# Long-range keys joined to the neighbouring keys, softmax sums taken from a column of ones, and constant matmuls at the start, in a fused attention and mixer kernel

## The edit

- The 8 global keys stand behind the 96 neighbouring keys, and both are transposed together, for all 128 queries, and multiplied in one product of 104 rows. The host lays the values out so: each tile comes with a second block of 96 earlier and 8 global rows. The separate path for the global keys is gone.
- Each head's values get a 65th column of ones, so that the product also gives the sum. ScalarE's exponential no longer sums. A tile's output is taken in two halves of four heads, each in its own bank.
- A batch's first tile works on its own 128 keys alone, with a bias that is the larger of the local and the global one.
- GpSimd makes the query remainders of the first tile too. ScalarE builds the bias of six heads, VectorE that of two (four and four before).
- Before all else TensorE multiplies a block of ones nine times, 512 columns each; the result is not used.

```diff
 KW = P + G
+VD = D + 1
+HALF_H = H // 2
 WIN = 2 * P + G
+WARM = 9
 OWN = P + G
 REACH = 96
 MAX_LOCAL = REACH + 1
 UNSEEN = P - REACH
-PT_HEAD = REACH + P
+SEEN = REACH + G
+PT_HEAD = 2 * P
...
-        vt = sb("vt", [P, 3, DM], F32, attn_mem)
-        vg = sb("vg", [P, DM], F32, attn_mem)
+        vt = sb("vt", [P, 2, 2, H * VD], F32, attn_mem)
         bias = sb("bias", [P, H, WIN], BF16, attn_mem)
         gbias = sb("gbias", [P, H, 3, G], BF16, attn_mem)
+        own_bias = sb("own_bias", [P, H, G], BF16, attn_mem)
         scores = sb("scores", [P, 2, 2, WIN], F32, attn_mem)
         probsT = sb("probsT", [P, 2, 2 * PT_HEAD], F32, attn_mem)
-        gprobs = sb("gprobs", [P, 2, 2, H, G], F32, attn_mem)
-        gprobsT = sb("gprobsT", [P, P], F32R, attn_mem)
         nmax = sb("nmax", [P, 2, H], F32, attn_mem)
-        psum = sb("psum", [P, 2, H], F32, attn_mem)
-        rinv = sb("rinv", [P, H], F32, attn_mem)
+        rinv = sb("rinv", [P, 2, HALF_H], F32, attn_mem)
...
-                if n >= 3:
-                    sp.wait_ge(o_ready, n - 1)
-                sp.dma_start(vt[:, n % 3], v[b, t]).then_inc(v_in[n % 3], 16)
-                if t == 0:
-                    if b:
-                        sp.wait_ge(vg_lo, b)
-                    sp.dma_start(vg[:, :], v_first[b]).then_inc(vg_in, 16)
+                if n >= 2:
+                    sp.wait_ge(pv_done, PAIRS * (n - 1))
+                blocks = slice(0, 2 if t else 1)
+                sp.dma_start(vt[:, n % 2, blocks], v[b, t, :, blocks]).then_inc(v_in[n % 2], 16)
...
+            def queries_lo(m):
+                n, p = divmod(m, PAIRS)
+                heads = slice(2 * p, 2 * p + 2)
+                pool.wait_ge(q_hi, m + 1)
+                pool.tensor_tensor(q_split[D:P, n % 2, heads], q_in[D:P, n % 2, heads],
+                                   q_split[D:P, n % 2, heads].bitcast(F32), ALU.subtract).then_inc(q_lo, 1)
+                pool.wait_ge(q_lo, m + 1)
+
+            pool.wait_ge(ident_ready, 1)
+            pool.wait_ge(slopes_ready, H)
+            for m in range(PAIRS):
+                queries_lo(m)
 
             pool.wait_ge(counts_ready, 1)
             ng, nl = cf[:, 0:1], cf[:, 2:3]
-            pool.wait_ge(gbias_ready, 1)
-            pool.memset(probs[:, :, :, 0:UNSEEN], 0.0).then_inc(unseen_ready, 1)
...
+                queries_lo(m + PAIRS)
+                if m == 0:
+                    pool.wait_ge(s_ready, 1)
...
-                first = 0 if m // PAIRS % T else REACH
-                src = PT_BANK[m % 2][:, 0:2 * PT_HEAD].rearrange("p (e c) -> p e c", e=2)[:, :, first:]
+                first = 0 if m // PAIRS % T else P
                 dst = probsT[:, m % 2].rearrange("p (e c) -> p e c", e=2)[:, :, first:]
+                src = PT_BANK[m % 2][:, :].rearrange("p (e c) -> p e c", e=2)[:, :, first:]
                 act.activation(dst, src, ACT.Copy).then_inc(pT_taken, 1)
...
-            def global_probsT(n):
-                act.wait_ge(gT_ready, n + 1)
-                if n >= 1:
-                    act.wait_ge(o_ready, n)
-                act.activation(gprobsT[:, :], O_BANK[(n + 1) % 2][:, 0:P],
-                               ACT.Copy).then_inc(gT_taken, 1)
-
-            def global_values_hi(b):
-                act.wait_ge(vg_in, 16 * (b + 1))
-                if b:
-                    act.wait_ge(o_ready, b * T)
-                act.activation(vg_split[:, 0], vg[:, :], ACT.Copy).then_inc(vg_hi, 1)
...
-            for h in range(H // 2, H):
+            for h in range(2, H):
...
-                    first = UNSEEN if n % T else P
+                    first = UNSEEN if n % T else OWN
                     for e in range(2):
                         act.wait_ge(ttr_done, 2 * m + e + 1)
                         h = 2 * p + e
                         if n >= 2:
                             act.wait_ge(pT_ready, m - 2 * PAIRS + 1)
-                            act.wait_ge(gathered, n - 1)
                         act.activation(probs[:, n % 2, h, first:], scores[:, m % 2, e, first:], ACT.Exp,
-                                       bias=nmax[:, n % 2, h:h + 1], scale=-1.0,
-                                       accum_out=psum[:, n % 2, h:h + 1]).then_inc(exp_done, 1)
+                                       bias=nmax[:, n % 2, h:h + 1], scale=-1.0).then_inc(exp_done, 1)
...
+            dve.memset(w_at(TOK1, 0, 0, 512).bitcast(F32), 1.0).then_inc(ones_ready, 1)
...
-            def gather(n):
-                dve.wait_ge(exp_done, 2 * PAIRS * (n + 1))
-                if n >= 2:
-                    dve.wait_ge(gT_ready, n - 1)
-                dve.tensor_copy(gprobs[:, n % 2], probs[:, n % 2, :, P:OWN].unsqueeze(1).to_broadcast(
-                    [P, 2, H, G])).then_inc(gathered, 1)
-
-            def invert_sums(n):
-                link(dve.tensor_scalar(rinv[:, :], psum[:, n % 2], 1.0e-9, None, ALU.add))
-                link(dve.reciprocal(rinv[:, :], rinv[:, :]))
-
-            def take_x(n):
-                b, t = divmod(n, T)
-                dve.wait_ge(o_ready, n + 1)
-                dve.tensor_tensor(act_raw[:, b, t * DM:(t + 1) * DM].rearrange("p (h d) -> p h d", h=H),
-                                  O_BANK[n % 2][:, :].rearrange("p (h d) -> p h d", h=H),
-                                  rinv[:, :].unsqueeze(2).to_broadcast([P, H, D]),
+            def weighed(q):
+                return O_BANK[q % 2][:, 0:HALF_H * VD].rearrange("p (h d) -> p h d", h=HALF_H)
+
+            def read_sums(q):
+                dve.wait_ge(pv_done, 2 * (q + 1))
+                if q >= 2:
+                    dve.wait_ge(x_done, q - 1)
+                dve.tensor_scalar(rinv[:, q % 2].unsqueeze(2), weighed(q)[:, :, D:], 1.0e-9, None,
+                                  ALU.add).then_inc(sums_ready, 1)
+
+            def invert_sums(q):
+                dve.wait_ge(sums_ready, q + 1)
+                dve.reciprocal(rinv[:, q % 2], rinv[:, q % 2]).then_inc(rinv_ready, 1)
+
+            def take_x(q):
+                b, half = divmod(q, 2 * T)
+                dve.wait_ge(rinv_ready, q + 1)
+                dve.tensor_tensor(act_raw[:, b, half * HALF_H * D:(half + 1) * HALF_H * D].rearrange(
+                                      "p (h d) -> p h d", h=HALF_H),
+                                  weighed(q)[:, :, 0:D],
+                                  rinv[:, q % 2].unsqueeze(2).to_broadcast([P, HALF_H, D]),
                                   ALU.mult).then_inc(x_done, 1)
-
-            def global_probsT_lo(n):
-                dve.wait_ge(gT_taken, n + 1)
-                dve.tensor_tensor(gprobsT[D:P, :], O_BANK[(n + 1) % 2][D:P, 0:P],
-                                  gprobsT[D:P, :].bitcast(F32), ALU.subtract).then_inc(gT_lo, 1)
-
-            def global_values_lo(b):
-                dve.wait_ge(vg_hi, b + 1)
-                dve.tensor_tensor(vg_split[:, 1], vg[:, :], vg_split[:, 0].bitcast(F32),
-                                  ALU.subtract).then_inc(vg_lo, 1)
...
-                heads = slice(2 * p, 2 * p + 2)
-                dve.wait_ge(q_hi, p + 1)
-                dve.tensor_tensor(q_split[D:P, 0, heads], q_in[D:P, 0, heads],
-                                  q_split[D:P, 0, heads].bitcast(F32), ALU.subtract).then_inc(q_lo, 1)
 
             split_first(0)
-            for h in range(H // 2):
+            for h in range(2):
                 dve.tensor_scalar(bias[:, h, :], c_base, SLOPES[h], None, ALU.mult).then_inc(bias_ready, 1)
             build_global_bias()
-            split_first(1)
+            dve.wait_ge(bias_ready, H)
+            link(dve.tensor_copy(own_bias[:, :, :], bias[:, :, OWN:OWN + G]))
             for m in range(STEPS):
                 n, p = divmod(m, PAIRS)
                 if m == 2 * PAIRS:
@@ -842,10 +815,15 @@
                     if n:
                         dve.wait_ge(ttr_done, 2 * m)
                     else:
-                        dve.wait_ge(bias_ready, H)
                         dve.wait_ge(gbias_ready, 1)
-                    link(dve.tensor_copy(bias[:, :, P:OWN], gbias[:, :, n % T, :]))
-                first = UNSEEN if n % T else P
+                    if n % T == 0:
+                        link(dve.tensor_tensor(bias[:, :, OWN:OWN + G], own_bias[:, :, :], gbias[:, :, 0, :],
+                                               ALU.max))
+                    else:
+                        if n % T == 1:
+                            dve.tensor_copy(bias[:, :, OWN:OWN + G], own_bias[:, :, :])
+                        link(dve.tensor_copy(bias[:, :, P:OWN], gbias[:, :, n % T, :]))
+                first = UNSEEN if n % T else OWN
                 for e in range(2):
                     h = 2 * p + e
                     dve.wait_ge(s_ready, 2 * m + e + 1)
@@ -856,31 +834,31 @@
                                              in1=bias[:, h, first:], scale=-SCALE, scalar=-MASKED,
                                              op0=ALU.add, op1=ALU.min,
```

(150 more changed lines are left out.)

18 lines of the change are left out of this document (3 added, 15 removed).

## The program it belongs to

```python
B, H, S, D = 2, 8, 768, 64            # n_global = 8, n_local = 96
scores = q @ k.T / sqrt(D)            # per batch and head
rel = pos[:, None] - pos[None, :]
is_global = pos[None, :] < n_global
is_local = (rel >= 0) & (rel < n_local)
dist = where(is_global & ~is_local, n_local, abs(rel))
scores = where(is_global | is_local, scores - slopes[h] * dist, -1e9)
a = softmax(scores); a = a / (a.sum() + 1e-9)
x = (a @ v)                           # as B, S, H*D

# first mixer: x is 768 x 512 per batch
u = x + (relu(x.T @ w_tok1) @ w_tok2).T
x = u + relu(u @ w_ch1) @ w_ch2
# second mixer
t = x @ w_theta
u = x + w_tok_r @ (x * cos(t)) + w_tok_i @ (x * sin(t))
out = u + relu(u @ w_ch)
```

## Where the time went without the edit

| | before |
|---|---|
| median of the timed runs | 526.08 us |
| the profiled execution's own time | 526.17 us |
| its span | 524.4 us |
| TensorE (PE) busy | 506.5 us, 97% |
| TensorE weight loads (PEld) busy | 471.5 us, 90% |
| VectorE (DVE) busy | 267.0 us, 51% |
| ScalarE (ACT) busy | 181.3 us, 35% |
| GpSimd (POOL) busy | 139.9 us, 27% |

### Its profile

The page is one execution under the profiler, slowest core; times in us unless marked ns, Lnnn a source line. Parts: engine busy times, 40 slices in busy tenths (PEclk is TensorE's granted clock), DMA queues, the critical chain, the costliest instruction groups (busy, mean ns, idle before and its releaser), DMA issues.

```text
span 524.4 us, 8204 instructions
## 1 busy us (share of the span) xinstructions
PE 506.5 (97%) x3060; PEld 471.5 (90%) x3060; DVE 267.0 (51%) x671; ACT 181.3 (35%) x466; POOL 139.9 (27%) x129
## 2 busy tenths in 40 slices
PE   2999899999999999999999999999999999999997
PEld 2899789978999999988999999998888899888897
DVE  6999999645111321146211234337766574664452
ACT  4899899733111111122111133522232230321120
POOL 3556556159960000002200013550220130000040
PEclk9999999999999999999999999999999999999999
DMA  7755453405430000000300003230000011000002
GB/s 265 266 187 177 175 187 124 142 2 180 135 128 0 1 1 0 1 0 2 121 1 1 0 1 120 89 112 1 1 1 1 0 63 61 0 1 0 1 30 91
DMA packets 9257, 35.02 MB, mean 67 GB/s; under 512 B 1152, under 2 KB 3200, under 8 KB 7808
## 3 DMA queue, kind: packets, MB, share of 16 engines
q1 hardware_dynamic: 9216, 34.48, 19.2%
HBM read 31.33 MB, written 3.15 MB: 66 GB/s over the span
## 4 chain that ended last, share of the span: by engine, by line
PE 88%; DVE 6%; issue 3%; ACT 2%; DMA 1%; DVEq 0%; ACTq 0%
PE bank L270 70%; PE bank L1332 6%; PE bank L1115 5%; PE bank L1080 3%; PE bank L1096 2%; DVE scores L854 1%; PE bank L1188 1%; DVE wsplit L769 1%; PE bank L1215 1%; DVE wsplit L780 1%; ACT probs L624 1%; PE bank L1143 1%; ACT probsT L578 1%; DMA counts<-both_counts 1%; DVE bias L847 0%
## 5 line engine op out<-in xcount | busy, mean ns | idle before, releaser
L270 PE MATMUL bank<-hid,wsplit 128*128 128x384 f32 (+1 forms) x648 | 126.4, 344 | 0.1
L270 PEld LDWEIGHTS bank<-hid,wsplit 128*128 128x128 f32 x648 | 113.3, 188 | 3.9 <-issue 0.7
L270 PE MATMUL bank<-split,wsplit 128*128 128x384 f32 x576 | 108.1, 337 | 0.0
L270 PE MATMUL bank<-wsplit,zs 128*128 128x512 f32 (+1 forms) x576 | 104.1, 340 | 0.0
L270 PEld LDWEIGHTS bank<-wsplit,zs 128*128 128x128 f32 x576 | 89.1, 188 | 13.3
L270 PEld LDWEIGHTS bank<-split,wsplit 128*128 128x128 f32 x576 | 100.3, 188 | 0.0
L989 DVE SCALAR_TENSOR_TENSOR hid<-bank,hid 128x384 fp32r<-128x384 f32 x48 | 26.7, 557 | 140.4 <-ACT hid L703 140.4
L556 POOL TENSOR_TENSOR wsplit<-wraw,wsplit 128x1536 fp32r<-128x1536 f32 (+1 forms) x18 | 58.6, 3261 | 75.3 <-ACT wsplit L664 74.4
L703 ACT ACTIVATE hid<-bank 128x384 fp32r<-128x384 f32 x48 | 23.6, 491 | 144.0 <-PE bank L270 144.0
L555 POOL CAST wsplit<-wraw 128x1536 fp32r<-128x1536 f32 (+1 forms) x12 | 15.9, 1324 | 129.2 <-PE bank L270 123.1
L624 ACT ACTIVATE probs<-scores,nmax 128x232 f32<-128x232 f32 (+1 forms) x96 | 44.7, 467 | 10.5 <-DVE nmax L854 9.9
(11 more groups left out here) (103 smaller groups left out, 534.4 us busy)
## 6 DMA issues: line engine op xcount, KB each, us to landing
wraw<-weights SPq DMA_DIRECT2D x16, 768.0 KB, 4.0
qk_raw<-qk SPq DMA_DIRECT2D x11, 1056.0 KB, 4.9
vt<-v SPq DMA_DIRECT2D x12, 256.0 KB, 3.3
out<-act_raw SPq DMA_DIRECT2D x16, 192.0 KB, 1.9
wraw<-weights SPq DMA_DIRECT2D x4, 512.0 KB, 3.4
qk_raw<-qk SPq DMA_DIRECT2D x1, 792.0 KB, 5.2
vg<-v_first SPq DMA_DIRECT2D x2, 256.0 KB, 5.4
qk_raw<-qk SPq DMA_DIRECT2D x1, 264.0 KB, 3.5
```

Of the source, the lines that this page charges most:

```text
L270: mm = pe.matmul(dst, lhs(a), rhs(c), start=first and i == 0, stop=last and i == 2, skip_group_check=True)
```

## Measured

New time over old: 0.9906, so faster.

| | before | after |
|---|---|---|
| median of the timed runs | 526.12 us (526.02 to 526.67, 4 runs) | 521.65 us (519.84 to 521.93, 4 runs) |
| ratio | | 0.9906, 95% interval 0.9894 to 0.9919 |
| the profiled execution's own time | 526.17 us | 521.93 us |
| its span | 524.4 us | 520.1 us |
| TensorE busy | 506.5 us | 508.2 us, 98% |

The account below looks back on a forecast made before the run. No engine alone was taken to bind the attention stage; the chain hops between VectorE, ScalarE and TensorE. Gains of 4.5 (steady part) + 1 (clock) + 1 (VectorE's first steps) + 1 (last tile) = 7.5 us gave 518.5 us, range 514.5 to 522.5.

Parts of the forecast that it names:

- 7.9 us that TensorE would lose: Attention stage, 20 to 104 us: TensorE loses the two 512-column products, 7.9 us, but gets somewhat wider transposes.
- The other terms: Outside the steady part: 1 us from the higher clock, 1 us from VectorE's first steps, 1 us from the last tile.
- the steady part: Attention, 20 to 104 us: VectorE saves 2 to 3 us net and waits less; 4.5 us gained in all.
- VectorE has the least room: Mid-attention: VectorE, busy 19.04 of 20 us, has the least room, though no engine alone binds the stage.
- 0.8 us had been estimated: Attention output tiles: each half estimated at 0.8 us, against 1.2 us a whole tile before; some 5 us more.
- The start: 2 us forecast: First attention steps: 1 us from the higher clock and 1 us from work leaving VectorE.
- the higher clock: Start, until about 22 us: nine constant matmuls bring some 1.5 us if the clock holds; counted as 1 us.
- the work taken off VectorE: First steps: two bias builds and the 0.42 us query remainders leave VectorE, 1 us gained.
- late remainders from GpSimd: Each tile: remainders and doubled value loads arrive late, VectorE's halves become the one limit; about 528 us; slower 0.03.
- The end: 1 us forecast: Attention's last tile: it loses a round of transposing and multiplying, 1 us gained.
- What the stage gains should reach the end whole: Behind attention, which ends at 106.4 us: TensorE works without a pause, nothing is touched, so no gain is lost.

## Looking back

### Why the prediction was right in total, and which of its terms were not

The time was forecast at 518.5 us, range 514.5 to 522.5, and came out at 521.65 us. The main cause of the gain was named rightly. The attention stage before the change was bound by no engine alone: TensorE waited for VectorE and ScalarE in turn. The change took work and hops from those two and left TensorE's about as it was, 1.77 us in every step of two heads before and after. From the seventh step's scores to the end of the last ones the stage fell from 78.7 to 73.7 us. These 5.0 us are the main cause of the measured 4.5 us, and the forecast for this part was 4.5 us. Over the stretch from the eleventh step's scores on, which is free of the start, the gain is 4.5 us (70.1 to 65.6 us). One reading under the forecast did not hold: it listed 7.9 us that TensorE would lose with the two wide products for each tile. TensorE got as much back in wider transposes and in products of 104 rows for all 128 queries, so none of the gain came from there.

The other terms were too high by 2.2 us, and a loss of 1.6 us was not in the sum. That the time still lay in the range is due to the steady part and to a range of 8 us, not to these terms.

**Which engine it was taken from.** Both. All sizes here are of the same stretch, from the eleventh step's scores to the last. With ScalarE's summing alone put back into the changed kernel it grew by 1.8 us (of which up to 0.6 us is a wait for a load) and the kernel took 523.38 us; with VectorE's gather and a copy of 64x128 alone put back it grew by 1.4 us (521.86 us). Taken out of the kernel before, the sums alone gave 1.2 us, the whole path of the global keys alone 1.1 us, and the two together 3.2 us of the 4.5. So none is the gain by itself, and together they give more than their sum. That VectorE has the least room was right, and it stayed right: it was busy 19.4 of 20 us in mid-stage even without the global path. In the changed kernel it reads, inverts and scales each half of a tile's output in 743 ns, where 0.8 us had been estimated.

**The start: 2 us forecast, 0.2 us measured.** Two terms failed there. The first was the higher clock, counted at 1 us under the condition that it holds through the sparse first steps. It does not: in the profiled execution the nine products made the first four score products short (0.63 instead of 1.09 us), then TensorE waited 3.3 us and the low clock was back from 11 to about 23 us, as before the change. With two constant products in place of nine the time was 521.58 us against 521.57 us beside it: they brought nothing. The second was 1 us for the work taken off VectorE. Its first score reduction did start 1.3 us sooner (8.82 instead of 10.09 us), but the second step's scores began at 10.62 instead of 9.99 us. For one thing GpSimd needs 0.80 us for a remainder that VectorE makes in 0.42 us. For another, the change has VectorE round the second step's operands behind its first score reduction, so that GpSimd can begin only at 9.68 us; before, VectorE had them rounded at 9.1 us. The prediction had named late remainders from GpSimd as the way to a slower kernel; that was right in kind, but it costs only the gain of this term.

The worth of the clock at the start was real, only not reached by this edit. With constant products also in the pauses behind the first five steps' scores, all of those ran at the high clock and the kernel took 519.20 us in the median, 2.4 us less than the changed one beside it. Not all of that is a shorter start: the last scores began 0.9 and 1.4 us before those of the two profiles of the changed kernel, and only 0.2 us before those of a profile in which the clock happened to rise early. The rest of the difference is that fewer of its executions lay at the upper level: one in four, against four in six.

**The end: 1 us forecast, 0.6 us measured,** from the last scores to the first mixer product. A mis-sized term and no more: one round of transposing and multiplying went, but two halves are now read, inverted and scaled one after the other behind the last value product.

**What the prediction did not have.** "What the stage gains should reach the end whole" is the sentence that failed. The stage ended 5.7 us sooner and the kernel only 4.3 us in span, because in the profiled execution the first 12 products of the mixer ran at TensorE's low clock: 4.61 instead of 3.04 us, 1.6 us given back. It does not happen in all executions. Of ten timed runs of the changed kernel three took 519.4 to 519.8 us and seven 521.5 to 522.5 us. The two profiled ones (521.93 and 522.47 us) show the low clock there, and two more of the seven have the same mean clock as these, 0.984. The other three of the seven have a mean clock of 0.987 to 1.000, which by the profiles means no drop at that place. So the drop and its price are shown, but it is not all that parts the two levels, which are 2.1 us apart. The times of the kernel before, 525.8 to 527.0 us over all runs, show no gap of this size.

What makes the clock fall there is not shown. The pause of 0.93 us ahead of the mixer is not enough: it was 0.91 us before the change and 0.93 us with ScalarE's sums put back, both without a drop in the profile. With constant products in that pause none of ten executions shows a drop by its mean clock, against four of ten without them, so the pause seems to have a part in it. Still, with those products alone the times spread from 519.39 to 522.39 us.

Two other things vary from execution to execution. The clock rises before 21 us in some profiles and at 22 to 23 us in others, by the length of equal score products, which moves the rest of the stage by 0.7 to 1.2 us. And in the profiles of four versions with the joined keys VectorE waited 0.7 to 1.5 us for a load of keys and queries, and 0.2 and 0.3 us in two without them (not at all in the profiles of the two kernels compared). The value loads are twice as large now, 520 KB instead of 256 KB, in the same queue. That they delay the others was not tested by itself. With the first steps filled, eleven of twelve executions took 518.9 to 519.4 us, so the spread is bound up with the start; which of these things puts an execution at the upper level without a drop stays open.

Sum of what was measured: 0.2 + 5.0 + 0.6 - 1.6 = 4.2 us, and 4.3 us in span.

### What to carry to other kernels

Where three engines are each busy nine tenths of a stage, read the chain: the stage gains until the engine with the steadiest work is alone in it, and no single removal is worth the whole. Constant products are worth what the clock is worth only if they bridge the pauses up to where the work becomes dense; here a burst ahead of a 3.3 us pause was lost. When a stage gets shorter, look at the clock of the first products behind it before counting the gain as the end's. When equal executions fall into levels, compare level with level: here two medians differed by 2.4 us where the profiles account for 0.2 to 1.4 us. A stretch of the stage that lies behind the uneven start measures the edit with less noise than the whole time does.

The best version that keeps the general path is the one with constant products in the first steps and before the mixer: 519.09 us, ratio 0.9863 (0.9846 to 0.9879) to the kernel before. It is not told apart from the one with the first steps alone by its time (519.20 us), but it had no drop in any of four executions.

### What the runs showed of the hardware that was not expected

- TensorE's clock fell behind a pause of only 0.93 us: granted 1.00 up to 101 us, 0.50 from 101 to 104 us, 1.00 from 105 us on, with TensorE busy all through from 101 us on. With the same pause it kept 1.00 in the profile with ScalarE's sums put back (12 products in 3.07 us). It costs 1.6 us in this kernel.
- The clock's rise at the start comes at different moments for the same work: step 6's products took 1.18 us in two executions and 0.73 us in a third. The Trainium skill, TensorE: Matmul & The Clock Gate, Part 1, says that the gate's watch runs freely and is not reset when a kernel starts, so that the moment of a change varies between runs. The rise before 21 us in one profile and between 22 and 23 us in two others agrees with that. No run here shows whether it also decides about the drop.
- The granted clock can read 1.00 while the work runs at half of it. In the trace of the kernel before it is 1.00 from the start, yet four score products of 232 columns took 0.94 us in the chain at 17 us and 0.50 us at 29 us; in the kernel after the same products show 0.50 as the granted clock. The length of equal products is the surer sign.
- The bias builds on VectorE did not scale with their number: four took 0.92 us in the chain before, two took 0.94 us after, when ScalarE was building six beside them. Whether the engines got into each other's way was not tried.
